# Two low parts of the experts' second weights computed on GpSimd instead of VectorE, with several small pieces of work reordered

## The edit

In each of the 16 rounds the low parts of the blocks A22 and S1 of the second weights go from VectorE to GpSimd: A22 at the end of place 1, S1 before S4 and A12 at the end of place 2. The semaphores `wd_ready` and `wd_tail` are counted anew, and the loads that overwrite `stage` wait for both. VectorE now makes A11 and S3 of the first round one slot later.

Beside that: the last four low parts of the third token pair's x, which GpSimd made, are made by VectorE in step 1 and ScalarE's `relu` and `snap` stand in another order there; the row sums of the Sinkhorn loop that stood before a gather stand behind it; the diagonal matrices of the normalisation are made by GpSimd; `norm(0)`, `scale_x` and `x_low(TP, ...)` stand later among VectorE's last gathers, and the scales are spread after six of the last `down` halves instead of four; one small sigmoid is executed on ScalarE ahead of the last layer; and the squares of the second pair start one step later. The diff is cut to its core.

```diff
@@ -164,7 +161,7 @@
-SQUARES = [MOE - 2, MOE, MOE + KC]
+SQUARES = [MOE - 2, MOE + 1, MOE + KC]
 SUMS = {p: {SQUARES[p] + 3 + i: i for i in range(4)} for p in (1, 2)}
 SPLITS = {p: {SQUARES[p] + 7 + i: (2 * i, min(2 * i + 2, 7)) for i in range(4)} for p in (1, 2)}
...
@@ -536,10 +534,14 @@
     def wd_ready_by(hf, o):
-        return (NPROD - 2) * hf + min(WD_COUNT[o], NPROD - 2)
+        return 3 * hf + {O_A11: 1, O_S3: 2, O_S2: 3}[o]
+
+    def wd_tail_by(hf, o):
+
+        return 4 * hf + {O_A22: 1, O_S1: 2, O_S4: 3, O_A12: 4}[o]
     def x_ready_by(n, o):
-        return NPROD * n + o + 1 - (X2_APART if n >= TP else 0)
+        return NPROD * n + o + 1
     def w1_block(u, o):
...
@@ -934,6 +933,12 @@
             nc.gpsimd.tensor_tensor(rinv[:, 0, :], msq[:], half[:], ALU.pow).then_inc(pow_done, 1)
+        def diagonals(p):
+            pool.wait_ge(norm_done, p + 1)
+            for k in range(GROUPS):
+                last = nc.gpsimd.tensor_scalar(diag[p][:, k, :], ident[:], rinv[:, 3, k:k + 1], None, ALU.mult)
+            last.then_inc(diag_ready, 1)
+
         def w1_low(u, o):
             if o == O_A11:
...
@@ -948,8 +953,7 @@
             pool.wait_ge(x_hi_done, NPROD * n + o + 1)
             nc.gpsimd.tensor_tensor(flat(x_lo[:, n, o]), flat(x_raw[:, n, o]),
-                                    flat(x_hi[:, n, o]).bitcast(fp32), ALU.subtract)\
-                .then_inc(x_ready if n < TP - 1 else x2_ready, 1)
+                                    flat(x_hi[:, n, o]).bitcast(fp32), ALU.subtract).then_inc(x_ready, 1)
         def half_low(i):
...
@@ -969,11 +973,14 @@
                     .then_inc(w1_tail, 2)
-        def wd_tails(hf):
-            for o in (O_S4, O_A12):
+        def wd_tails(hf, which):
+            for o in which:
                 pool.wait_ge(wd_hi_done, NPROD * hf + WD_COUNT[o])
-                nc.gpsimd.tensor_tensor(wd_lo[:, :, o, :], wd_raw[:, :, o, :], wd_hi[:, :, o, :].bitcast(fp32),
-                                        ALU.subtract).then_inc(wd_tail, 1)
+                if o == O_S1:
+                    pool.wait_ge(wd_summed, 5 * hf + WD_TURNED)
+                src = staged(hf, None, o) if o == O_A22 else wd_raw[:, :, o, :]
+                nc.gpsimd.tensor_tensor(wd_lo[:, :, o, :], src, wd_hi[:, :, o, :].bitcast(fp32), ALU.subtract)\
+                    .then_inc(wd_tail, 1)
         for u in range(2):
...
@@ -1006,9 +1013,6 @@
                 for k in range(4):
                     w1_sum(2 * hf + 1, k)
-            if s == 1:
-                for o in range(3, NPROD):
-                    x_low(2, o)
             if place == 1:
                 for n in range(3):
...
@@ -1027,21 +1031,23 @@
             h_sum(s, O_T1)
             h_sum(s, O_T3)
-            if s == SQUARES[0] + 1:
-                root(0)
             if split_at(s) is not None and split_at(s) % 2:
                 half_low(split_at(s))
...
             if place == 0 and s:
                 w1_tails(2 * hf + 1)
+            if place == 1:
+                wd_tails(hf, (O_A22,))
             if place == 2:
-                wd_tails(hf)
+                wd_tails(hf, (O_S1, O_S4, O_A12))
         for s in range(MOE):
...
         h_sum(MOE - 1, O_T2)
         h_sum(MOE - 1, O_T4)
+        root(0)
+        diagonals(0)
         for k in (0, 1, 3):
             x_sums(TP, k)
...
@@ -1264,9 +1271,11 @@
             snap(s, 1)
             if s == 1:
+                relu(s, O_B11)
+                snap(s, 2)
                 high(0, 1)
                 high(0, 2)
-            if s < PLAIN:
+            elif s < PLAIN:
                 relu(s, O_B11)
             high(s, 0)
...
@@ -1355,6 +1365,7 @@
         high(MOE - 1, 2)
         high(MOE - 1, 3)
+        nc.scalar.activation(warm[:], ones[:, 0:E], ACT.Sigmoid)
         for o in range(4):
             x_high(TP, o)
...
@@ -1430,9 +1441,7 @@
         def wd_low(hf, o):
             dve.wait_ge(wd_hi_done, NPROD * hf + WD_COUNT[o])
-            if o == O_S1:
-                dve.wait_ge(wd_summed, 5 * hf + WD_TURNED)
-            src = staged(hf, None, o) if o in (O_A11, O_A22) else wd_raw[:, :, o, :]
+            src = staged(hf, None, o) if o == O_A11 else wd_raw[:, :, o, :]
             nc.vector.tensor_tensor(wd_lo[:, :, o, :], src, wd_hi[:, :, o, :].bitcast(fp32), ALU.subtract)\
                 .then_inc(wd_ready, 1)
...
@@ -1548,10 +1557,7 @@
             link(nc.vector.tensor_tensor(rinv[:, 2, :], rinv[:, 1, :], msq[:], ALU.mult))
             link(nc.vector.tensor_scalar(rinv[:, 1, :], rinv[:, 2, :], -0.5, 1.5, ALU.mult, ALU.add))
-            link(nc.vector.tensor_tensor(rinv[:, 3, :], rinv[:, 0, :], rinv[:, 1, :], ALU.mult))
-            for k in range(GROUPS):
-                last = nc.vector.tensor_scalar(diag[p][:, k, :], ident[:], rinv[:, 3, k:k + 1], None, ALU.mult)
-            last.then_inc(diag_ready, 1)
+            nc.vector.tensor_tensor(rinv[:, 3, :], rinv[:, 0, :], rinv[:, 1, :], ALU.mult).then_inc(norm_done, 1)
         def scale_x(p, t, chunks=range(DC)):
...
@@ -1610,7 +1616,7 @@
                 i = SINK_TAKEN.index((s, k))
                 sinkhorn_cols(i)
-                if i < SINK_STEPS - 1:
+                if i < SINK_STEPS - 1 and k:
                     sinkhorn_rows()
             if s == SQUARES[0] + 1 and k == 3:
...
@@ -1626,10 +1632,10 @@
                     w1_lows(unit, first, end)
             if place == 1:
-                for o in ((), (O_A11, O_S3), (), (O_A22,))[k] if hf else ((), (O_A11,), (O_S3,), (O_A22,))[k]:
+                for o in ((), (O_A11, O_S3), (), ())[k] if hf else ((), (), (O_A11, O_S3), ())[k]:
                     wd_low(hf, o)
             if place == 2:
-                for o in ((), (O_S2,), (), (O_S1,))[k]:
+                for o in ((), (O_S2,), (), ())[k]:
                     wd_low(hf, o)
...
@@ -1642,7 +1648,7 @@
                 scale(s, O_B11)
             if s == 1:
-                for o in range(3):
+                for o in range(6):
                     x_low(2, o)
             if d >= 0 and not even:
...
@@ -1652,14 +1658,17 @@
             if d >= 0:
                 gather(d, O_A11 if even else O_S1)
+            if (s, 0) in SINK_TAKEN[:-1]:
+                sinkhorn_rows()
             weights(s, 1)
             if s > 1:
                 low(s - 1, 3)
+            small_work(s, 1)
+            add(s, 1)
             if s == 1:
+                x_low(2, 6)
                 low(0, 0)
                 low(0, 1)
-            small_work(s, 1)
-            add(s, 1)
             small_work(s, 2)
             if s >= PLAIN:
...
@@ -1686,21 +1695,21 @@
             s, d = MOE - 1, DOUBLES - 1
             gather(d - 1, O_A12)
-            norm(0)
             low(s, 1)
             gather(d, O_A11)
             low(s, 2)
+            norm(0)
             gather(d, O_S3)
             low(s, 3)
+            gather(d, O_S2)
             scale_x(0, 0)
-            gather(d, O_S2)
+            gather(d, O_A22)
             scale_x(0, 1)
-            gather(d, O_A22)
+            gather(d, O_S1)
             x_low(TP, O_B11)
+            gather(d, O_S4)
             x_low(TP, O_B21)
-            gather(d, O_S1)
             sum_t3()
-            gather(d, O_S4)
             gather(d, O_A12)
             x_low(TP, O_T2)
...
@@ -1924,9 +1933,10 @@
                 pe.wait_ge(h_ready[PART_OF[o]], 2 * d + 2)
                 if d % TP == 0:
-                    pe.wait_ge(wd_ready, wd_ready_by(hf, o))
-                    if o in (O_S4, O_A12):
-                        pe.wait_ge(wd_tail, 2 * hf + (1 if o == O_S4 else 2))
+                    if o in (O_A11, O_S3, O_S2):
+                        pe.wait_ge(wd_ready, wd_ready_by(hf, o))
+                    else:
+                        pe.wait_ge(wd_tail, wd_tail_by(hf, o))
                 if d == 0 and o == O_A11:
                     pe.wait_ge(turned_out, x_job(MPAIRS - 1, 1) + 1)
...
@@ -2084,7 +2090,7 @@
         for n, (o, c) in enumerate(DN_END):
             down(DOUBLES - 1, o, c)
-            if n == 3:
+            if n == 5:
                 spread_scales(0, 0)
                 spread_scales(0, 1)
...
```

More of the change, by code:

```diff
@@ L115 @@
 PLAIN = 2 * ROUND
-X2_APART = NPROD - 3
 SPLIT_STEPS = [s for s in range(MOE) if split_at(s) is not None]
@@ L327, in build @@
     msq = att("msq", [P, GROUPS], fp32, GROUPS * 4)
+    warm = att("warm", [P, E], fp32, E * 4)
     half = att("half", [P, GROUPS], fp32, GROUPS * 4)
@@ L399, in build @@
     x_ready = sem("x_ready")
-    x2_ready = sem("x2_ready")
     t3_summed = sem("t3_summed")
@@ L444, in build @@
     pow_done = sem("pow_done")
+    norm_done = sem("norm_done")
     diag_ready = sem("diag_ready")
@@ L619, in load_stage @@
                 sp.wait_ge(wd_ready, wd_ready_by(hf - 1, O_S2))
+                sp.wait_ge(wd_tail, wd_tail_by(hf - 1, O_A22))
                 sp.wait_ge(wd_summed, 5 * (hf - 1) + WD_TURNED)
@@ L643, in keep_x_hi @@
         def keep_x_hi(n, o):
```

(9 more changed lines are left out.)

## What the kernel has to compute

```python
# x: (2304, 512) from masked attention, 8 heads of 64
logits = x @ w_gate                       # (2304, 8)
P = np.exp(logits - logits.max())
for _ in range(8):                        # Sinkhorn scaling
    P /= P.sum(1, keepdims=True) + 1e-09
    P /= P.sum(0, keepdims=True) + 1e-09
    P *= N / E
for e in range(E):                        # w1[e]: 512 x 1024, w2[e]: 1024 x 512
    out += P[:, e:e + 1] * (np.maximum(x @ w1[e], 0.0) @ w2[e])
# last layer, d_ff 1536
rms = np.sqrt(np.mean(x * x, axis=-1, keepdims=True) + 1e-06)
xn = x / rms * rms_g
g = xn @ w_gate
y = (g / (1 + np.exp(-g)) * (xn @ w_val)) @ w_out
```

## Baseline

| | |
|---|---|
| median of three runs | 2063.77 us |
| the profiled execution, its own time | 2059.16 us |
| its span in the profile | 2057.1 us |
| granted TensorE clock, mean | 0.993 |
| busy: TensorE (PE) | 1988.2 us (97%) |
| busy: VectorE (DVE) | 1695.3 us (82%) |
| busy: GpSimd (POOL) | 1076.1 us (52%) |
| busy: ScalarE (ACT) | 800.3 us (39%) |
| TensorE busy in 110 to 400 us (first expert steps, Sinkhorn) | 265.1 of 290 us |
| TensorE busy in 400 to 1500 us (steady rounds) | 1077.1 of 1100 us |
| TensorE busy in 1500 to 1640 us (end of the experts) | 128.8 of 140 us |
| TensorE busy in 1700 to 2057 us (last layer) | 353.3 of 357 us |
| TensorE waited for a gather (L1503) in 110 to 400 us | 7.5 us, 6 times |
| TensorE waited for a low part of `h` (L1539) in 400 to 1500 us | 11.2 us, 24 times |
| low part `wd_lo` from `stage` on VectorE, 128x512 | median 1.491 us, shortest 0.681, x32 |
| low part `wd_lo` from `wd_raw` on VectorE, 128x512 | median 1.770 us, shortest 0.675, x48 |
| low part `wd_lo` on GpSimd, 128x512 | median 1.605 us, x32 |

### Profiler output for the unedited kernel

The page is one execution under the profiler, slowest core; times in us unless marked ns, Lnnn a source line. Parts: engine busy times, 40 slices in busy tenths (PEclk is TensorE's granted clock), DMA queues, the critical chain, the costliest instruction groups (busy, mean ns, idle before and its releaser), DMA issues. The chain is left out here.

```text
span 2057.1 us, 32445 instructions
## 1 busy us (share of the span) xinstructions
PE 1988.2 (97%) x11450; PEld 1898.3 (92%) x11451; DVE 1695.3 (82%) x2237; ACT 800.3 (39%) x1461; POOL 1076.1 (52%) x894
## 2 busy tenths in 40 slices
PE   9989998989999999999999999999999799999999
PEld 7879998889999999999999999999999799999998
DVE  6765878889889899988988999898998877777666
ACT  5643443333333334334343333333333334334332
POOL 2793647756767666676766766666675310110000
PEclk9999999999999999999999999999999999999999
DMA  6684646667677767768676866867683345455553
GB/s 209 217 314 177 229 172 224 205 200 268 212 262 251 253 214 268 248 214 283 226 257 217 284 224 219 302 214 246 234 278 123 123 169 196 167 205 194 202 198 113
DMA packets 248671, 453.09 MB, mean 220 GB/s; under 512 B 19536, under 2 KB 129728, under 8 KB 248512
## 3 DMA queue, kind: packets, MB, share of 16 engines
q1 hardware_dynamic: 248512, 451.02, 63.9%
HBM read 407.62 MB, written 43.33 MB: 219 GB/s over the span
## 5 line engine op out<-in xcount | busy, mean ns | idle before, releaser
L909 POOL TENSOR_TENSOR h_raw<-h_raw,h_raw 128x384 f32<-128x384 f32 x384 | 455.9, 1202 | 396.8 <-DVE h_raw L1529 296.1
L1198 ACT ACTIVATE h_split<-h_raw 128x768 fp32r<-128x768 f32 (+1 forms) x384 | 283.2, 763 | 711.1 <-POOL h_raw L909 666.0
L1889 PE MATMUL ps<-h_split,wd_hi 128*128 128x384 f32 x1344 | 457.4, 340 | 33.4 <-DVE h_split L1539 16.5
L1539 DVE TENSOR_TENSOR h_split<-h_raw,h_split 128x768 fp32r<-128x768 f32 (+1 forms) x384 | 436.5, 1140 | 60.2 <-POOL h_raw L909 46.5
L1889 PE MATMUL ps<-x_hi,w_hi 128*128 128x384 f32 x1344 | 457.6, 340 | 21.3 <-ACT h_raw L1164 10.8
L1891 PE MATMUL ps<-h_split,wd_lo 128*128 128x384 f32 x1344 | 451.0, 336 | 0.0
L1890 PE MATMUL ps<-h_split,wd_hi 128*128 128x384 f32 x1344 | 450.8, 335 | 0.0
L1890 PE MATMUL ps<-x_lo,w_hi 128*128 128x384 f32 x1344 | 450.7, 335 | 0.0
L1891 PE MATMUL ps<-x_hi,w_lo 128*128 128x384 f32 x1344 | 450.6, 335 | 0.0
L1503 DVE TENSOR_TENSOR acct<-ps,acct 128x768 f32<-128x768 f32 x324 | 307.2, 948 | 21.7 <-PE ps L1891 21.6
L1889 PEld LDWEIGHTS ps<-h_split,wd_hi 128*128 128x128 f32 x1344 | 253.2, 188 | 53.1 <-DVE h_split L1539 33.1
(11 more groups left out here) (175 smaller groups left out, 3007.9 us busy)
## 6 DMA issues: line engine op xcount, KB each, us to landing
x_hi<-kept_xh SPq DMA_DIRECT2D x329, 384.0 KB, 4.7
x_lo<-kept_xl SPq DMA_DIRECT2D x329, 384.0 KB, 5.7
plan_b<-kept_plan SPq DMA_DIRECT2D x45, 384.0 KB, 8.1
wb_hi<-kept_hi SPq DMA_DIRECT2D x18, 896.0 KB, 4.6
wb_lo<-kept_lo SPq DMA_DIRECT2D x18, 896.0 KB, 6.4
wa_hi<-kept_hi SPq DMA_DIRECT2D x17, 896.0 KB, 4.5
wa_lo<-kept_lo SPq DMA_DIRECT2D x17, 896.0 KB, 6.3
kept_hi<-half_hi SPq DMA_DIRECT2D x24, 448.0 KB, 4.7
```

The source lines that it names most:

```text
L909: nc.gpsimd.tensor_tensor(hidden(s, o)[2], hidden(s, a)[2], hidden(s, b)[2], ALU.subtract)\
L1198: nc.scalar.activation(hi, src, ACT.Copy).then_inc(h_hi_done[n], 1)
L1539: nc.vector.tensor_tensor(lo, src, hi.bitcast(fp32), ALU.subtract).then_inc(h_ready[n], 1)
L1889: nc.tensor.matmul(out_ap, a_hi, b_hi, start=first, stop=False, **free)
```

## Timing with the edit

Run time went up by 0.6%.

The changed kernel took 2075.27 us, the median of four runs (2072.16 to 2076.17), against 2063.46 us for the kernel before in the same comparison. The ratio is 1.006, with a 95% interval of 1.0048 to 1.0072: about 12 us slower. The profiled execution took 2072.16 us itself; its span is 2070.3 us.

The account below looks back on a forecast made before the run. TensorE, busy 97% of the span with about 69 us idle, was taken to bound the kernel. Gains of 5 + 4 + 2 + 1 = 12 us gave 2052 us, taken as 2054 us for overlap, range 2046 to 2064 us.

Parts of the forecast that it names:

- VectorE gets lighter, so 0.3 us a round are gained: Steady rounds: VectorE loses two operations a round, GpSimd gains two; 0.3 us a round gained, 5 us in all.
- The opposite case: Places 2 and 3: GpSimd's late block sums make TensorE wait 1 us or more a round; about 2070 us; slower 0.11.
- the Sinkhorn rounds: Sinkhorn and first rounds: with row sums behind the gather, most long TensorE waits for gathers go; 4 us gained.
- the end: End of the experts: 2 us from x low parts put behind a gather, 1 us from the earlier table load.

Follow-up runs that it names:

- S1 alone: The changed kernel with only A22's low part back on VectorE, S1's staying on GpSimd: 2070.24 us, 1.0041 of the kernel before.
- A22 alone: The changed kernel with only S1's low part back on VectorE, A22's staying on GpSimd: 2067.26 us, 1.0025 of the kernel before.

## Review

### Why the prediction was wrong

**The outcome and its cause.** 2054 us was forecast, in a range of 2046 to 2064 us; the kernel took 2075.3 us, 12 us more than before. The cause is where the two low parts of the experts' second weights were put on GpSimd. With both (of the blocks A22 and S1) back on VectorE, and every other edit kept, the kernel took 2058.8 us, 16.5 us less (15.5 us by the ratios of both to the kernel before). With both on GpSimd but in its idle time in the middle of the third step of each round, it took 2061.2 us. So 14 of the 16.5 us belong to the position, and about 2.4 us to GpSimd having the work at all. TensorE did not wait for the two low parts themselves: in the profile after, its only wait for GpSimd is one of 2.4 us, for the diagonals at the end.

**The step that failed: "VectorE gets lighter, so 0.3 us a round are gained".** The forecast counted VectorE's operations as gain and named GpSimd's later block sums only as a brake. It took TensorE's waits for low parts of the hidden blocks to be spread over the whole round; in a steady round of the profile before there were two of them, of 0.45 and 0.32 us, and none stood right behind the two operations that were moved. In the profile before, the chain at the boundary from the third to the fourth step reads: GpSimd's sums end at 926.05 us, ScalarE starts a high part at 926.09 us, ScalarE copies PSUM at 926.84 us, TensorE starts at 927.36 us after a wait of 0.32 us for that copy. A chain that already ends in a wait of TensorE has no slack, and the change put one more subtraction into it: GpSimd's low parts there took 4.42 us instead of 3.16 us (about 4.8 us was forecast). Its whole stretch, from the sums ahead of these low parts to the end of the sums behind them, went from 8.46 to 9.28 us, and the step of the round that holds it from 15.68 to 16.51 us; the pieces around the stretch kept their lengths to 0.01 us. TensorE's wait at its end became 0.92 us, and one at the third step, behind a low part of a hidden block, grew from 0.45 to 0.70 us. So 0.83 us were lost in each steady round instead of 0.3 us gained. Over 14 rounds that is 11.6 us of loss where 5 us of gain for 16 rounds stood in the sum.

**What the saved work on VectorE bought there.** Only 0.45 us, and that on GpSimd: its two block sums behind the low parts took 2.95 us instead of 3.40 us, without VectorE's operation beside them. VectorE lost an operation of 1.77 us and its wait for GpSimd's sums grew from 0.98 to 2.22 us. VectorE was busy 82% of the span, but at this point it stood behind GpSimd.

**The opposite case was named and given too little weight.** The forecast's strongest case for the other side, with 0.11 for slower, was that GpSimd would deliver the block sums late and TensorE would wait 1 us or more a round, for about 2070 us. That is the mechanism and nearly the size. What was missing is ScalarE: its queue stood between GpSimd's sums and TensorE, and the page of the profile put 666 us of ScalarE's idle time down to those sums. GpSimd's 52% busy share hid that it had no room in this stretch.

**The stretch as a whole is critical, not one operation in it.** With ScalarE's copy moved ahead of its wait for the sums, the kernel still took 2072.8 us: the 0.92 us wait went and one of 0.45 us came behind VectorE, which waited for the same sums. With GpSimd's block sums moved ahead of its low parts it took 2074.8 us: the sums were early, the next GpSimd work (the half sums of the last layer's weights) was late, and ScalarE waited for that. In the one late round that has no half sums this order cost 0.08 us instead of 1.41 us. Only taking the work out of the stretch helped.

**VectorE and GpSimd slow each other, a second and smaller part.** A low part of 128x384 on VectorE, both of whose inputs lie in SBUF, took 0.55 us with GpSimd idle and 1.64 us beside GpSimd's subtraction, while an add of the same size with one operand in PSUM took 0.55 us beside GpSimd's sums. The Trainium skill, page "SBUF — State Buffer", section "Who interferes with whom", says that a VectorE instruction with two SBUF inputs contends with a GpSimd instruction that reads SBUF, and that one with at most one SBUF input, outside the 2-port modes, does not. This trace agrees, with the two figures before. In the middle of the third step this cost shows alone: VectorE's 128x768 low part took 2.05 us instead of 0.95 us beside the moved work, and the steady rounds lost some 0.2 us each (1.81 us over eight). The Trainium skill, page "Perfetto Trace Analysis", section "Optimizing Scalar/DVE Operations", warns that moving work between these two engines might not help; even in the best position that was tried the move was worth nothing here, 2061.2 against 2058.8 us.

**The other terms of the sum.** For the Sinkhorn rounds 4 us of gain were forecast, and for the end 3 us. All the other edits together gave 3 us (0.15%, by the interval 1 to 5 us, with the two low parts back on VectorE). The waits for gathers before 400 us did go, from 7.5 to 1.9 us. But waits of 4.4 us for low parts of the second weights stand there in the changed kernel (1.5 us before), and one of 2.0 us for a low part of x that VectorE now makes. At the end the gather's 3.91 us fell to 0.98 us, and waits of 2.4 us for the diagonals and 2.93 us for the put-off low parts of x came instead, so that this stretch gained 1 us, not 3, and even that is within what the same order gives from one execution to the next (456.7 to 457.9 us in six of seven traces with these edits, 461.2 us in the other, 458.9 us before). TensorE's fall to the lower of its two clock levels (1.2 GHz) behind a long wait did not go either: the mean granted clock was 0.77 in 1615 to 1630 us before, behind the gather, and 0.83 in 1640 to 1660 us after, behind the low parts of x. The diagonals took 3.99 us on GpSimd and 1.26 us on VectorE.

**What stays open.** The costs of the two low parts don't add: in the steady rounds S1 alone costs about as much as both, and A22 alone three quarters of that. For S1 the reason is in the rows: alone it makes GpSimd's stretch 9.28 us, as both do. For A22 alone it is not worked out; in that kernel, GpSimd's next work came beside a low part of 128x768 on VectorE, which took 2.62 us instead of 0.94 us. The 16.5 us are not placed as a whole either. In the two traces the changed kernel falls behind the one with both low parts back by 6.5 us over the last eight rounds, 0.82 us each, but by only 2.1 us from the 12th to the 48th step, where the latter loses a lead that it had. The profiled executions are 10.9 us apart, not 16.5 us, and executions of the same order already differ by some 2 us by the twelfth step, so one profile each doesn't settle the rest.

### What to carry to other kernels

Before work is moved to an engine that is "half idle", find in the timeline what that engine does between its last input and the moment at which the bottleneck engine next waits, and follow its results through the in-order queues of every engine between. A wait of a few tenths of a microsecond of the bottleneck at the end of such a chain means that the chain has no slack, and work added to it is paid for in every round. The same work in a gap of the same engine cost 14 us less here; reordering inside the full stretch gave nothing.

### What the runs showed of the hardware

VectorE's slowdown beside GpSimd depends on where its operands lie, not on its size: 128x384 with both inputs in SBUF took 0.55 us alone and 1.64 us beside GpSimd's subtraction; the add from PSUM stayed at 0.54 to 0.56 us in each case. The price is what is left of GpSimd's instruction: where a VectorE operation with both inputs in SBUF began while a single GpSimd instruction was under way, it ended its own time alone (0.55, 0.68 and 0.95 us for 384, 512 and 768 elements), less some 0.1 us, after that instruction ended. So it was in 87 of 88 cases in the profile before and in 103 of 104 in the profile after, counting those in which the timeline shows the GpSimd instruction by itself and more than 0.3 us of it were left. An example: GpSimd's subtraction ended at 914.69 us and VectorE's low part, begun at 913.48 us, at 915.12 us.

GpSimd waits in the same way. In the kernel with both low parts in its idle time, its 128x512 subtraction took 1.3 to 1.4 us where no such VectorE operation was under way at its start (4 cases); with one under way it ended 1.14 to 1.16 us after that one ended (29 cases), which made 1.6 to 2.0 us of it. Three in a row took 5.54 us where VectorE had operations from SBUF beside them, and 4.42 us where VectorE waited for the last quarter. So moving an operation from VectorE to GpSimd changes the price of the operations on both sides.
